# Chunked attention and two MoE layers on one core: inputs laid out by the host, scores and attention values as 64x64 matmuls

## The chip, the cores and the metric

The kernel is one program on one core of a Trainium2 chip. The metric is the device time in microseconds of one execution. Everything that the host does to its arrays before and after the launch is outside that time.

## The reference

```python
# attention: q, k, v are [8 batches, 8 heads, 576, 64]; chunks of 64 positions attend within themselves
scores = 0.125 * q_c @ k_c.T                    # [64, 64] for each batch, head, chunk
attn = exp(scores - max); attn /= sum(attn) + 1e-9
out = attn @ v_c
x = out.transpose(0, 2, 1, 3).reshape(4608, 512)
# layer 1: d_ff 2048, ELU;   layer 2: d_ff 1536, gated
h = x @ w_in;  y = where(h > 0, h, exp(min(h, 0)) - 1) @ w_out
z = (sigmoid(y @ w_gate) * (y @ w_val)) @ w_out2
```

All arrays are fp32. 8 x 9 chunks x 8 heads give 576 small attention problems.

## The kernel before

**Tiles.** The 576 positions are 9 tiles of one chunk (`TILES`). A tile holds this chunk of all 8 batches: 512 tokens, in 4 groups (`GROUPS`) of 128. A group is two batches (c = 0, 1) of 64 tokens each, with 8 heads in 4 pairs (a), each pair with e = 0, 1.

**The two layers.** Layer 1 runs over the 9 tiles, then layer 2 over the 9 tiles. Both keep their weights in SBUF, split into a rounded part and the rest, so that a product is three fp32r matmuls (function `three`, L705 to L709, the matmul itself in L708). A tile of layer 1 has 16 blocks "up" and 16 "down" in the order of `blocks`, each of 12 matmuls of 128x128 by 512. Each block is a slot t = 0 to 31.

**Attention within layer 1.** While layer 1 works on tile n, the attention of tile n+1 is fitted behind the blocks of certain slots. For group g it is: transposes of q and k on VectorE in slot 6g (`transpose_q` L501, `transpose_k` L507), scores on TensorE, the row maximum and the exponential in slot 6g+2 (`score` L668, `shift_scores` L514, `exp_scores` L326), the division in slot 6g+3 (`normalise` L523), the transposes of the probabilities on TensorE and their copies in slot 6g+5 (`turn_probs` L679, `copy_probs_T` on both ScalarE L330 and VectorE L539), and the product with v in slot 6g+7 (`attend` L686, copied out by `stage_x` L335). Every engine walks through its slots in program order.

The scores of the two batches of a group are separate: k is stored with zeros (`k_T`, the two heads of a pair on different partitions), so one matmul has 128 contraction rows, 64 stationary columns and 128 moving ones. The probabilities are a 128x128 block per head with zeros off the diagonal (`probs`), so there are 8 transposes a group, and `attend` again has 128 rows, 64 stationary columns and 128 moving ones. These are plain fp32: `score` and `attend` have 8 calls a group each, and the trace shows two matmuls for each call (576 over the 36 groups).

**The start.** For tile 0 nothing of layer 1 is there to hide behind. The four groups of q, k and v are loaded by 12 pairs of DMAs (`load_first` L193), one of each kind from ScalarE's queue, the others from SP's. q and k are transposed on TensorE (`turn`, L656), copied to SBUF (`copy_first` L454, `copy_first_kT` L622), and the groups follow each other in a written order (L816 to L829). The first two up blocks are done in two halves (`project_up_first` L721), and tile 0 places its attention slots 3 later (`LATER`).

**Loads and stores.** SP issues all others in one program order: `load_qkv` (16 DMAs for q, 16 for k and 8 for v a tile), the weights (`load_w1`, `load_w2`), the layer 1 result to a scratch tensor in DRAM and back (`store_y`, `load_y`), and the output. The output of the last tile leaves in four DMAs, one for each group, in L291 to L294:

```python
for g in range(GROUPS):
    sp.wait_ge((z_evac_act, z_evac_dve)[g % 2], GROUPS // 2 * (TILES - 1) + g // 2 + 1)
    sp.dma_start(out_v[:, g, bass.ts(TILES - 1, CHUNK), :], z_rows[:, g, :]).then_inc(z_stored, 16)
```

There `out_v` has the dimensions (c, g, s, m), so that the destination of one of these is 2 x 64 rows of 512 numbers.

Of the kernel before, what the change touches and what calls it, by code (L numbers as in the profile page):

```python
# [6 lines left out]
def attention_moe_program(nc, q, k, v, w_in, w_out, w_gate, w_val, w_out2, y_scratch, out):  # L31
# [6 lines left out]
    BATCH, HEADS, SEQ, HD = q.shape  # L38
    CHUNK = 64
    TILES = SEQ // CHUNK  # L40
    TOK = BATCH * CHUNK
    GROUPS = TOK // P
    PAIRS = HEADS // 2
    DM = HEADS * HD
    KT = DM // P
    FB1 = w_in.shape[1] // P
    FB2 = w_gate.shape[1] // P
# [24 lines left out]
    Q_AT, K_AT, S_AT, P_AT, O_AT = at(0), at(0), at(2), at(5), at(7)  # L72
# [3 lines left out]

    w_in_v = w_in.rearrange("(k p) f -> p k f", p=P)
    w_gate_v = w_gate.rearrange("(k p) f -> p k f", p=P)
    w_val_v = w_val.rearrange("(k p) f -> p k f", p=P)
    out_v = out.rearrange("(g c s) m -> c g s m", c=2, g=GROUPS)  # L80

    ctx = ExitStack()
    with ctx:
# [16 lines left out]
        QUAD = 32  # L100
        qk_in = nc.alloc_sbuf_tensor_at("qk_in", [P, 2, GROUPS, DM], F32, offset=arena_at + 4 * 2 * BLK1 * FB1)
        q_in, k_in = qk_in[:, 0], qk_in[:, 1]
        assert 2 * BLK1 * FB1 + 2 * GROUPS * DM <= ARENA and HD == 2 * QUAD and CHUNK == 2 * QUAD

# [8 lines left out]
        q_T = sb("q_T", [P, PAIRS, P])  # L113

        k_T = sb("k_T", [P, PAIRS, 2, 2, CHUNK])
        expd = sb("expd", [P, HEADS, CHUNK])

        probs_both = sb("probs_both", [P, 2, HEADS, P])
        probs, probs_T = probs_both[:, 0], probs_both[:, 1]

        z_rows = probs_both[:, :, :, :].rearrange("p a h k -> p (a h k)").rearrange("p (g m) -> p g m", g=GROUPS)
        rowmax = sb("rowmax", [P, HEADS])
        rowsum = sb("rowsum", [P, HEADS])
        rowsum_eps = sb("rowsum_eps", [P, HEADS])
        rowinv = sb("rowinv", [P, HEADS])
# [3 lines left out]
        bank = [ctx.enter_context(nc.psum_tensor(f"bank{n}", [P, 512], F32)) for n in range(8)]  # L129
        UP_BANK, VAL_BANK = 4, 6  # L130


        first_q_loaded = [sem(f"first_q_loaded{g}") for g in range(GROUPS)]
        first_k_loaded = [sem(f"first_k_loaded{g}") for g in range(GROUPS)]
        q_loaded = [sem("q_loaded0"), sem("q_loaded1")]
        k_loaded = [sem("k_loaded0"), sem("k_loaded1")]
# [5 lines left out]
        id_zeroed, id_ready, zeroed, table_in = sem("id_zeroed"), sem("id_ready"), sem("zeroed"), sem("table_in")  # L142
# [3 lines left out]
        q_turned, k_turned = sem("q_turned"), sem("k_turned")  # L146
        qT_ready, kT_ready = sem("qT_ready"), sem("kT_ready")
# [32 lines left out]

        def wait(eng, semaphore, count):

            if not isinstance(count, int) or count > 0:
                eng.wait_ge(semaphore, count)

        def chunk_rows(src, tile, g, c):

            return src[2 * g + c, :, bass.ts(tile, CHUNK), :].rearrange("h s d -> s h d")

        def half_room(dst, c):  # L190
            return dst[c * CHUNK:(c + 1) * CHUNK, :].rearrange("p (h d) -> p h d", h=HEADS)

        def load_first(eng, g, c):  # L193

            eng.dma_start(half_room(q_in[:, g, :], c), chunk_rows(q, 0, g, c)).then_inc(first_q_loaded[g], 16)
            eng.dma_start(half_room(k_in[:, g, :], c), chunk_rows(k, 0, g, c)).then_inc(first_k_loaded[g], 16)
            eng.dma_start(half_room(v_rows[:, g, :], c), chunk_rows(v, 0, g, c)).then_inc(v_loaded[g], 16)
# [4 lines left out]
        def _(sp):  # L202
            def load_blocks(src, dst, tile, duo, semaphore):


                heads = src.rearrange("b (a e) s d -> e (b a) s d", e=2)
                n = 2 * 2 * PAIRS
                for e in range(2):
                    for t in range(2):
                        room = dst[(2 * e + t) * QUAD:(2 * e + t + 1) * QUAD, 2 * duo:2 * duo + 2, :].rearrange(  # L210
                            "p g (x r d) -> p (g x) r d", r=2, d=QUAD)
                        for r in range(2):
                            rows = heads[e, n * duo:n * (duo + 1), bass.ds(tile * CHUNK + r * QUAD, QUAD), t * QUAD:(t + 1) * QUAD]
                            sp.dma_start(room[:, :, r, :], rows.rearrange("x p d -> p x d")).then_inc(semaphore[duo], 16)

            def load_qkv(tile, duo):
                before = GROUPS * (tile - 1) + 2 * duo + 2
                sp.wait_ge(qT_ready, before)
                load_blocks(q, q_in, tile, duo, q_loaded)
                sp.wait_ge(kT_ready, 2 * before)  # L220
                load_blocks(k, k_in, tile, duo, k_loaded)
                for g in (2 * duo, 2 * duo + 1):
# [35 lines left out]
            for g in range(1, GROUPS):  # L258
                for c in range(2):
                    load_first(sp, g, c)  # L260
# [603 lines left out]
```

## Time and profile before

| | us |
|---|---|
| median of 3 runs | 1841.25 |
| lowest, highest | 1841.02, 1841.81 |
| span of the profiled execution, first to last instruction | 1839.6 |
| TensorE busy in it | 1798.8 (98%) |
| VectorE, ScalarE, GpSimd busy | 810.8, 468.0, 81.4 |
| DMA, mean over the span | 41 GB/s |

The profiled execution is known by its span alone. The span leaves out what lies around the program: the median is 1.65 us above it. PE is TensorE's matmuls, PEld its weight loads, DVE VectorE, ACT ScalarE, POOL GpSimd, SP the engine that issues most DMAs; a q behind a name is that engine's sequencer. L708 is line 708 of the kernel.

### The profile page before, as it was taken

How to read it: one execution, taken by the hardware profiler on the slowest of the kernel's cores; microseconds unless marked ns; L12 is line 12 of the kernel's file. 1: busy time of each engine (PE TensorE's matmuls, PEld its weight loads, DVE VectorE, ACT ScalarE, POOL GpSimd, SP SyncE). 2: the span in 40 equal slices, each digit the busy share in tenths (PEclk: the TensorE clock that was granted, in tenths of full speed). 3: DMA queues.
4: the chain of work that ended last, by engine and by line, in shares of the span. 5: the costliest groups of instructions: out<-in, count | busy, mean ns of one | idle time of the engine just before them, and what ended most of it. 6: DMA issues, size and time to landing. Idle time of an engine off the chain costs nothing.

```text
span 1839.6 us, 22440 instructions
## 1 busy us (share of the span) xinstructions
PE 1798.8 (98%) x8840; PEld 1474.7 (80%) x8840; DVE 810.8 (44%) x1287; ACT 468.0 (25%) x758; POOL 81.4 (4%) x34
## 2 busy tenths in 40 slices
PE   7999999999999999999999999999999999999995
PEld 5778888888888888888888888888888888888884
DVE  6767676666757676765641212121212212121211
ACT  4332232323232322323342212121211111121210
POOL 2320000000000000000332000000000000000000
PEclk9999999999999999999999999999999999999997
DMA  9604040211304040202240101000010101010000
GB/s 197 153 6 87 7 81 11 58 33 35 56 0 91 0 86 6 57 0 80 86 131 1 46 1 46 0 19 27 0 46 0 46 0 46 0 46 0 23 0 23
DMA packets 214277, 74.88 MB, mean 41 GB/s; under 512 B 183272, under 2 KB 203752, under 8 KB 211944
## 3 DMA queue, kind: packets, MB, share of 16 engines
q1 hardware_dynamic: 212664, 74.08, 17.2%
q10 hardware_dynamic: 1584, 0.39, 0.1%
q8 instruction: 20, 0.33, 0.1%
q14 instruction: 9, 0.07, 0.0%
HBM read 55.57 MB, written 18.87 MB: 40 GB/s over the span
## 4 chain that ended last, share of the span: by engine, by line
PE 94%; DVE 3%; ACT 1%; DMA 0%; SPq 0%; issue 0%; ACTq 0%
PE bank L708 88%; PE bank L692 2%; PE bank L683 2%; PE bank L675 2%; DVE act L576 1%; DVE probs_both L535 1%; ACT act_hi L362 0%; DVE rowsum_eps L528 0%; DVE act L578 0%; DMA qk_in<-in_q 0%; DVE act_lo L580 0%; ACT act L356 0%; DVE rowsum L526 0%; ACT weights L320 0%; DVE act L568 0%; PE bank L658 0%
## 5 line engine op out<-in xcount | busy, mean ns | idle before, releaser
L708 PE MATMUL bank<-x_hi,weights 128*128 128x512 f32 x2864 | 887.3, 391 | 1.2 <-DVE act L578 1.2
L708 PEld LDWEIGHTS bank<-x_hi,weights 128*128 128x128 f32 x2864 | 535.3, 188 | 116.2 <-issue 5.5
L708 PE MATMUL bank<-x_lo,weights 128*128 128x512 f32 x1432 | 557.6, 389 | 0.0
L708 PE MATMUL bank<-act_hi,weights 128*128 128x512 f32 x1152 | 361.7, 395 | 0.5 <-DVE act_lo L580 0.5
L708 PEld LDWEIGHTS bank<-x_lo,weights 128*128 128x128 f32 x1432 | 269.0, 188 | 56.2
L708 PE MATMUL bank<-weights,act_hi 128*128 128x512 f32 x864 | 266.1, 389 | 0.0
L602 DVE TENSOR_TENSOR act<-act,bank 128x512 f32<-128x512 f32 x108 | 74.2, 687 | 417.6 <-PE bank L708 413.6
L708 PEld LDWEIGHTS bank<-act_hi,weights 128*128 128x128 f32 x1152 | 211.7, 188 | 47.6 <-issue 5.5
L708 PE MATMUL bank<-act_lo,weights 128*128 128x512 f32 x576 | 224.5, 390 | 0.0
L708 PEld LDWEIGHTS bank<-weights,act_hi 128*128 128x128 f32 x864 | 162.2, 188 | 33.7
L416 ACT ACTIVATE act_hi<-act 128x512 fp32r<-128x512 f32 x108 | 68.3, 632 | 456.5 <-PE bank L708 395.9
L604 DVE TENSOR_TENSOR act_lo<-act,act_hi 128x512 fp32r<-128x512 f32 x108 | 77.0, 713 | 235.2 <-ACT act_hi L416 235.2
L708 PE MATMUL bank<-weights,act_lo 128*128 128x512 f32 x432 | 168.1, 389 | 0.0
L580 DVE TENSOR_TENSOR act_lo<-act,act_hi 128x512 fp32r<-128x512 f32 x144 | 99.7, 692 | 145.6 <-ACT act_hi L362 145.6
L356 ACT ACTIVATE act<-act 128x512 f32<-128x512 f32 x144 | 90.9, 631 | 277.0 <-DVE act L568 277.0
L362 ACT ACTIVATE act_hi<-act 128x512 fp32r<-128x512 f32 x144 | 91.0, 632 | 270.2 <-DVE act L578 178.7
L568 DVE TENSOR_SCALAR act<-bank 128x512 f32<-128x512 f32 x144 | 99.1, 688 | 90.8 <-PE bank L708 88.8
L708 PEld LDWEIGHTS bank<-act_lo,weights 128*128 128x128 f32 x576 | 108.2, 188 | 22.9
L407 ACT ACTIVATE act<-bank 128x512 f32<-128x512 f32 x108 | 64.4, 596 | 202.8 <-PE bank L708 202.8
L578 DVE SCALAR_TENSOR_TENSOR act<-bank,act 128x512 f32<-128x512 f32 x144 | 99.6, 692 | 4.9
L576 DVE TENSOR_SCALAR act<-act 128x512 f32<-128x512 f32 x144 | 78.0, 541 | 43.6 <-ACT act L356 39.8
L708 PEld LDWEIGHTS bank<-weights,act_lo 128*128 128x128 f32 x432 | 81.1, 188 | 16.8
(55 smaller groups left out, 793.1 us busy)
## 6 DMA issues: line engine op xcount, KB each, us to landing
y_scratch<-stage SPq DMA_DIRECT2D x9, 1024.0 KB, 4.3
stage<-y_scratch SPq DMA_DIRECT2D x9, 1024.0 KB, 9.1
v_rows<-in_v SPq DMA_DIRECT2D x71, 128.0 KB, 2.9
qk_in<-in_q SPq DMA_DIRECT2D x128, 64.0 KB, 2.5
qk_in<-in_k SPq DMA_DIRECT2D x128, 64.0 KB, 2.4
out<-probs_both SPq DMA_DIRECT2D x16, 512.0 KB
raw<-in_moe_w_out SPq DMA_DIRECT2D x28, 256.0 KB, 5.4
raw<-in_moe_w_in SPq DMA_DIRECT2D x16, 256.0 KB, 5.5
```

Source lines behind the costliest of these rows:

```text
L356: nc.scalar.activation(act32[:, f % 2, :], act32[:, f % 2, :], ACT.Exp).then_inc(elu_exp, 1)
L362: nc.scalar.activation(act_hi[:, f % 2, :], act32[:, f % 2, :], ACT.Copy).then_inc(g_hi_ready, 1)
L407: nc.scalar.activation(act32[:, f % 2, :], bank[UP_BANK + f % 2][:, :], ACT.Sigmoid).then_inc(sig_done, 1)
L416: nc.scalar.activation(act_hi[:, f % 2, :], act32[:, f % 2, :], ACT.Copy).then_inc(a_hi_ready, 1)
L568: nc.vector.tensor_scalar(half, pre[:, :], 0.0, None, ALU.min).then_inc(min_done, 1)
L576: nc.vector.tensor_scalar(half, half, -1.0, None, ALU.add).then_inc(elu_less1, 1)
L578: nc.vector.scalar_tensor_tensor(half, pre[:, :], 0.0, half, ALU.max, ALU.add).then_inc(g_ready, 1)
L580: nc.vector.tensor_tensor(act_lo[:, f % 2, :], half, act_hi[:, f % 2, :].bitcast(F32), ALU.subtract).then_inc(g_lo_ready, 1)
L602: nc.vector.tensor_tensor(half, half, bank[VAL_BANK + f % 2][:, :], ALU.mult).then_inc(a_ready, 1)
L604: nc.vector.tensor_tensor(act_lo[:, f % 2, :], half, act_hi[:, f % 2, :].bitcast(F32), ALU.subtract).then_inc(a_lo_ready, 1)
L675: last = nc.tensor.matmul(dst[half, a * P:(a + 1) * P], q_T[:, a, half], k_T[:, a, c, :, :].rearrange("p e s -> p (e s)"), start=True, sto ...
L708: last = nc.tensor.matmul(dst, stationary, moving, start=start and j == 0, stop=stop and j == 2)
```

## The change

The host now passes four arrays: q and k side by side and already transposed for each tile and group (`qk`, head dimension of batch c on partitions 64c to 64c+63), v in the rows of SBUF, and each weight block in the rows of SBUF. It also puts the output, which the kernel now writes as (tile, partition, group x column), back in order. The weights are the same and so is what the layers compute. Every load and store has 128 rows, one for each partition.

```diff
+        qk_in = nc.alloc_sbuf_tensor_at("qk_in", [P, GROUPS, 2, HEADS, CHUNK], F32, offset=...)
-        k_T = sb("k_T", [P, PAIRS, 2, 2, CHUNK])
-        probs_both = sb("probs_both", [P, 2, HEADS, P])
+        probs = sb("probs", [P, PAIRS, 2, CHUNK])
+        probs_T = sb("probs_T", [P, PAIRS, 2, CHUNK])
+        z_rows = v_rows
+        # left(duo), right(duo): columns 0:256 and 256:512 of two neighbouring banks, [P, 2, 256]
+        ATTN_DUO = 3
+        FIRST_DUO = (3, 1, 0, 3)

 # SP
+            def load_qkv(tile, groups):
+                for g in groups:
+                    sp.wait_ge(scores_done, GROUPS * (tile - 1) + g + 1)
+                    load_qk(sp, tile, g)
+                    sp.wait_ge(attn_done, GROUPS * (tile - 1) + g + 1)
+                    load_v(sp, tile, g)
+            for g in range(GROUPS):
+                load_qk(sp, 0, g)
+            for f in range(W1_AHEAD):
+                load_w1(f)                       # one DMA of 512 KB, was two
+            load_qkv(1, EARLY)
...
-                sp.dma_start(out_v[:, g, bass.ts(TILES - 1, CHUNK), :], z_rows[:, g, :]).then_inc(z_stored, 16)
+                sp.dma_start(out[TILES - 1, :, g * DM:(g + 1) * DM], z_rows[:, g, :]).then_inc(z_stored, 16)

 # ScalarE: all of the transposed probabilities in one copy; the start
+            for g in range(GROUPS):
+                load_v(act, 0, g)
...
             for g in range(GROUPS):
                 exp_scores(0, g)
-                if g == 0:
-                    copy_first(1)
-                else:
-                    copy_first_probs_T(g - 1)
-                    if g + 1 < GROUPS:
-                        copy_first(g + 1)
+                if g >= 1:
+                    copy_probs_T(0, g - 1, left(FIRST_DUO[g - 1]))

 # VectorE
-                transpose_q(tile, Q_AT[t])
-                transpose_k(tile, K_AT[t])
-                copy_probs_T(tile, P_AT[t], bank[6])
-                for c in range(2):
-                    half = slice(c * CHUNK, (c + 1) * CHUNK)
-                    nc.vector.tensor_tensor(probs[half, :, half], expd[half, :, :], ...)
+                nc.vector.tensor_tensor(probs[:, :, :, :], expd[:, :, :, :], ...)

 # TensorE
+            def score(g, dst):
                 for a in range(PAIRS):
                     for c in range(2):
+                        for e in range(2):
+                            rows = slice(c * CHUNK, (c + 1) * CHUNK)
+                            last = nc.tensor.matmul(dst[e * CHUNK:(e + 1) * CHUNK, c, a * CHUNK:(a + 1) * CHUNK],
+                                                    qk_in[rows, g, 0, 2 * a + e, :], qk_in[rows, g, 1, 2 * a + e, :], ...)
+            def turn_probs(tile, g, dst):
+                for a in range(PAIRS):
+                    last = nc.tensor.transpose(dst[:, a // 2, (a % 2) * P:(a % 2 + 1) * P],
+                                               probs[:, a, :, :].rearrange("p c s -> p (c s)"), identity[:, :])
+            def attend(tile, g, dst):
+                pe.wait_ge(id_ready, 1)
                 for a in range(PAIRS):
+                    for c in range(2):
+                        for e in range(2):
+                            h, rows = 2 * a + e, slice(c * CHUNK, (c + 1) * CHUNK)
+                            last = nc.tensor.matmul(dst[e * CHUNK:(e + 1) * CHUNK, c, a * CHUNK:(a + 1) * CHUNK],
+                                                    v_rows[rows, g, h * HD:(h + 1) * HD], probs_T[rows, a, e, :], ...)
+                # attention(): ahead of score(), a wait for x_staged of the group before
+                # moe1_tile(): ahead of the block of slot 6g+2, a wait for qk_loaded[g]
-            turn_first(0, bank[4], bank[5])
-            score(0, 0, bank[6])
-            turn_first(1, bank[4], bank[5])
-            score(0, 1, bank[3])
+            for g in range(GROUPS - 1):
+                pe.wait_ge(qk_loaded[g], 16)
+                score(g, left(FIRST_DUO[g]))
             for g in range(GROUPS):
+                turn_probs(0, g, left(FIRST_DUO[g]))
+                if g + 2 >= GROUPS:
                     project_up_first(g + 2 - GROUPS, 0, GROUPS // 2)
+                attend(0, g, right(FIRST_DUO[g]))
+                if g == 1:
+                    pe.wait_ge(x_lo_ready, 1)
+                    pe.wait_ge(qk_loaded[GROUPS - 1], 16)
+                    score(GROUPS - 1, left(FIRST_DUO[GROUPS - 1]))
```

Both matmuls of the attention now have 64 contraction rows (64c and up), 64 stationary columns (written to PSUM partitions 64e and up) and 64 moving ones; there are 16 calls a group of each. The batches c = 0 and 1 go to two banks.

## Rows read from the trace of the kernel before

**Rows 1.** Page, first part: busy us (share of the span) xinstructions, TensorE.
```profile
PE 1798.8 (98%) x8840; PEld 1474.7 (80%) x8840; DVE 810.8 (44%) x1287; ACT 468.0 (25%) x758; POOL 81.4 (4%) x34
```
**Rows 2.** Chain of waits, whole span: start us, us, what xinstructions.
```profile
325.62 24.70 PE bank L708 x108
...
426.26 24.70 PE bank L708 x108
...
930.13 887.03 PE bank L708 x3912
```
**Rows 3.** Busy time by stretch: a tile of layer 1, then the end.
```profile
core 0: us, PE busy (x) PEld busy (x) DVE busy (x) ACT busy (x) POOL busy (x), PEclk, DMA share, GB/s
140.80:241.40 100.60, 100.60 (x546) 81.58 (x545) 67.58 (x115) 29.70 (x50) 0.00 (x0) 1.00 0.21 43
...
1825.00:1839.20 14.20, 0.00 (x0) 0.00 (x0) 0.00 (x0) 0.00 (x0) 0.00 (x0) 0.50 0.13 50
```
**Rows 4.** Groups by shape, whole span: xcount | busy us, mean ns | idle before.
```profile
L511 DVE STREAM_TRANSPOSE k_T<-qk_in 64x512 f32<-64x512 f32 x64 | 43.8, 684 | 1.0
...
L675 PE MATMUL bank<-k_T,q_T 128*64 128x128 f32 x576 | 41.1, 287 | 2.9 <-ACT k_T L458 1.1 <-DVE k_T L625 0.9 <-DVE k_T L511 0.7
L692 PE MATMUL bank<-probs_both,v_rows 128*64 128x128 f32 x576 | 39.4, 279 | 1.7 <-ACT probs_both L465 1.4 <-issue 0.3
L683 PE MATMUL bank<-identity,probs_both 128*128 128x128 f32 x288 | 39.4, 282 | 5.4 <-DVE probs_both L535 5.2
...
L504 DVE STREAM_TRANSPOSE q_T<-qk_in 128x512 f32<-128x512 f32 x32 | 22.5, 703 | 0.0
```
**Rows 5.** Timeline of TensorE in steady layer 1: start us, us, then the instructions.
```profile
610.37 0.39 PE L708 MATMUL bank<-act_lo,weights 128*128 128x512 f32 x1
610.69 1.09 PE L675 MATMUL bank<-k_T,q_T 128*64 128x128 f32 x16
611.71 0.73 PE L708 MATMUL bank<-x_hi,weights 128*128 128x512 f32 x2
612.29 0.39 PE L708 MATMUL bank<-x_lo,weights 128*128 128x512 f32 x1
...
620.01 1.03 PE L683 MATMUL bank<-identity,probs_both 128*128 128x128 f32 x8
620.80 0.71 PE L708 MATMUL bank<-act_hi,weights 128*128 128x512 f32 x2
```
**Rows 6.** Chain of waits in the first 80 us.
```profile
5.21 5.69 DMA qk_in<-in_q
10.95 1.99 PE bank L658 x8
12.96 0.68 DVE k_T L625
...
15.42 0.70 DVE probs_both L535
```
**Rows 7.** Timeline of TensorE, entry into layer 1.
```profile
37.26 1.19 PE L730 MATMUL bank<-x_hi,weights 128*128 128x256 f32 x8 [0.79 <-ACT x_hi L445]
...
41.60 0.73 PE L708 MATMUL bank<-x_hi,weights 128*128 128x512 f32 x2 [1.24 <-DVE act L578]
...
50.72 1.09 PE L675 MATMUL bank<-k_T,q_T 128*64 128x128 f32 x16 [0.66 <-DVE k_T L511]
...
62.81 1.97 PE L683 MATMUL bank<-identity,probs_both 128*128 128x128 f32 x8 [2.59 <-DVE probs_both L535]
64.43 1.20 PE L708 MATMUL bank<-x_hi,weights 128*128 128x512 f32 x2
```
**Rows 8.** Timeline at the end: SP's last issues, VectorE's last copy.
```profile
1815.83 9.74 SPq L293 DMA_DIRECT2D out<-probs_both  x4
...
1817.19 0.69 DVE L652 COPY probs_both<-bank 128x512 f32<-128x512 f32 x1 [0.60 <-PE bank L708]
```
**Rows 9.** DMA issues by line: xcount, KB each, median us to landing.
```profile
y_scratch<-stage SPq DMA_DIRECT2D x9, 1024.0 KB, 4.3
...
v_rows<-in_v SPq DMA_DIRECT2D x71, 128.0 KB, 2.9
```

More of the change, by code:

```diff
@@ L37, in attention_moe_program @@
     P = 128
[L38 to L42, printed above, removed]
+    TILES, GROUPS = v.shape[0], v.shape[1]
+    DM = v.shape[3]
+    CHUNK = HD = P // 2
+    TOK = GROUPS * P
+    HEADS = DM // HD
     PAIRS = HEADS // 2
-    DM = HEADS * HD
     KT = DM // P
-    FB1 = w_in.shape[1] // P
-    FB2 = w_gate.shape[1] // P
+    FB1, FB2 = w1.shape[0], w2.shape[0]
     SCALE = float(HD) ** -0.5
@@ L202, in _ @@
         def _(sp):
[L203 to L222, printed above, removed]
+            def load_qkv(tile, groups):
+                for g in groups:
+                    sp.wait_ge(scores_done, GROUPS * (tile - 1) + g + 1)
+                    load_qk(sp, tile, g)
                     sp.wait_ge(attn_done, GROUPS * (tile - 1) + g + 1)
-                    for c in range(2):
-                        sp.dma_start(half_room(v_rows[:, g, :], c), chunk_rows(v, tile, g, c)).then_inc(v_loaded[g], 16)
+                    load_v(sp, tile, g)
             def store_y(tile):
@@ L419, in evacuate_z @@
                 act.wait_ge(z_done, FB2 * (tile + 1))
-                wait(act, z_stored, 32 * tile)
+                wait(act, z_stored, 16 * tile)
                 for g in range(GROUPS // 2):
@@ L588, in evacuate_z @@
                 dve.wait_ge(z_done, FB2 * (tile + 1))
-                wait(dve, z_stored, 32 * tile)
+                wait(dve, z_stored, 16 * tile)
                 for g in range(GROUPS // 2, GROUPS):
@@ L655, in _ @@
         def _(pe):
-            def turn(rows, dst):
-                for a in range(PAIRS):
-                    last = nc.tensor.transpose(dst[:, a * P:(a + 1) * P], rows[:, a * P:(a + 1) * P], identity[:, :])
-                return last
-            def turn_first(g, q_dst, k_dst):
-                pe.wait_ge(first_q_loaded[g], 32)
-                turn(q_in[:, g, :], q_dst).then_inc(q_turned, 1)
-                pe.wait_ge(first_k_loaded[g], 32)
-                turn(k_in[:, g, :], k_dst).then_inc(k_turned, 1)
@@ L760, in moe1_tile @@
                 for t, (kind, f, before) in enumerate(blocks(FB1)):
+                    slot = t - LATER if first else t
+                    if slot in S_AT and not last:
+                        pe.wait_ge(qk_loaded[S_AT[slot]], 16 * (tile + 2))
                     if kind == "up":
@@ L767, in moe1_tile @@
                     if not last:
-                        attention(tile + 1, t - LATER if first else t)
+                        attention(tile + 1, slot)
             def gate_val_block(tile, f, first):
```

264 lines of the change are left out of this document (96 added, 168 removed).

## The prediction

> **What bounds the kernel now.** I read the page's first part, then the chain of waits, then the busy times by stretch, then the groups by shape and the timelines around the places that the change touches. TensorE is busy 98% of the span [rows 1]. The chain of waits is TensorE's own matmul line over long pieces, among them one of 887 us without a break [rows 2], and in a steady tile of layer 1 TensorE is busy 100.60 of 100.60 us, with VectorE at 68 and ScalarE at 30 [rows 3]. So from about 66 us to the last matmul near 1817 the time is the sum of TensorE's instructions. Work removed from VectorE, ScalarE or the DMA queues is worth nothing there. Three stretches are different: the start, where engines wait for each other until 37.3 us; the first tile, where TensorE waits at 50.7 and 62.8 us [rows 7]; and the end. There all engines are idle over 14.2 us while the DMA engines are 13% busy at 50 GB/s [rows 3]. The last copy ends at 1817.9 [rows 8], and the span goes on to 1839.6.
>
> **A, the end.** The four last stores have 2 x 64 rows each as their destination, and 0.13 of the DMA engines is 2 of 16. So 1 MB is moved by two of them. The changed stores have 128 rows on both sides. A store of 1 MB with 128 rows lands in 4.3 us, a load of 128 KB with rows in 2.9 [rows 9], and each of the four is 256 KB, with three of them already issued before the last copy ends. I take 3.4 us after 1817.9, that is 1821.3 instead of 1839.6: -18.3 us (bounds: -17, where it takes 4.3 or a little more, and -18.8, where it takes 2.9). The Trainium skill's page "DMA: Bandwidth & Descriptors", section "Why a DMA increments its semaphore by 16 and not by 1", says that a DMA runs on the largest number up to 16 that divides the outermost size on both sides: 2 before, 16 after; with that rule the stores are spread over eight times as many engines.
>
> **B, the turning of the probabilities.** Eight transposes take TensorE from 620.01 to 620.80 and delay the next matmuls a little, together 0.87 us or 109 ns each [rows 5]. There are four instead of eight, of the same shape. 32 groups lie in the TensorE-bound part: 32 x 4 x 0.109 = -13.9 us. The bounds are -13.9 and -11, if the entry into the transposes has a fixed part of 0.1 us.
>
> **C, scores and values.** The row before a score starts at 610.37 and the third matmul behind it at 612.29. That is 1.92 us, of which three of the block's own matmuls are 0.68 (24.70 us for 108 makes 0.228 each, [rows 2]). So a score slot costs TensorE 1.24 us: 16 matmuls starting over 1.02 us (64 ns each), and 0.2 for going into the other tiling and out [rows 5]. `attend` has the same shape and count [rows 4]. The change makes 32 matmuls of 64 columns out of 16 of 128, so the columns streamed are the same 2048, and the two changes of tiling stay. What a matmul of 64 columns costs no row shows. From below: if all four 64x64 quarters work at once, where now two column halves do, half of 1.02 goes, -0.51 a slot. From above: if a small matmul with its weight load costs as much as today's 64 ns, 32 of them take 2.05, +1.03 a slot. I take the columns as what counts, since the 128-column matmuls of a transpose, with twice the stationary columns, take 109 ns and these 64: the time follows the size of the operands, not the number of instructions. For the doubled number of instructions I add 0.09 a slot (35 ns a matmul instead of 32). 64 slots: +5.8 us, with the bounds -33 and +66. This is by far the widest term.
>
> **D, the start.** The chain of waits of the first 80 us begins with the load of the second group's q (until 10.90) and then goes through things that are gone: three pieces of TensorE turning q and k (the first 1.99 us, the other two about 1), three copies of k on VectorE (0.68 each), and four second halves of the division (0.70 each) [rows 6]. Together they are 4 + 2 + 2.8 = 8.8 us. The loads of q and k shrink from 16 to 4, so that the second group no longer waits until 10.9, but what is late next is VectorE's own chain of reductions, at about 4 us a group. Tile 0's score also needs the first half megabyte, which with v beside it I expect at about 5 us (1 MB takes 4.3, [rows 9]); before, it started at 8.6. I take -9 us for the entry at 37.26 [rows 7]. Bounds: -5, if the weights' rounding or their loads are late next, and -13.
>
> **E, the first tile.** TensorE stands 0.66 us at 50.72 for the transposed k and 2.59 us at 62.81 for the probabilities; after the second stall eight transposes take 1.97 us instead of 1.03 and the next matmuls are slow as well [rows 5, 7], the lower of the clock's two levels, about 1.5 us in all. VectorE's chain up to 62.81 loses a transposition of q (0.70) and two of k (0.68 each) [rows 4] and one half of the division, 2.8 us, so the second stall should be gone, and the first with it. Of 4.7 us I take -4 (bounds -6, with the small later stalls of this kind, and 0, if the earlier start finds the weights late).
>
> **F, at nothing.** VectorE's transposes and one of two copies of the probabilities in the steady tiles (-2.8 us a group and more) lie beside a TensorE that never waits. ScalarE copies all of the probabilities alone now, one instruction. The new waits: `score` of a group waits for the values of the group before to be copied out. That copy can start when `attend` ends in slot 6g+1, and a whole block of 12 matmuls (2.7 us) lies ahead of the score, against about 1.5 us for the exponential and the copy ahead of it on ScalarE. If this cover were gone, it would cost up to 0.5 us a group. The wait for q and k ahead of the block stands a tile, 100 us, after the scores that free the buffer; SP issues far fewer DMAs than before. If it were late, all of layer 1 would be queued behind it on TensorE. The loads of w2 as one DMA are covered in the same way, by 8 tiles.
>
> **Sum** against the span of the profiled execution: 1839.6 - 18.3 - 13.9 + 5.8 - 9 - 4 = 1800.2, and with the 1.65 us around the span 1801.9. I predict 1802 us.
>
> **Rivals.**
> *Small matmuls cost as much as large ones (A1).* A matmul is bound by its instruction and its weight load, not by 64 columns. For it: no row shows one starting less than about 55 to 64 ns after another on average, and a weight load of 64 columns comes with each. Against it: the transposes' 109 ns. Each slot would take 2.05 instead of 1.02. Without C the rest is -45.2 us, so this gives 1841.25 - 45.2 + 66 = 1862, slower than before. The point from which it decides is 64 x (32p - 1.02) = 45.2, p = 54 ns a matmul. The skill's page "TensorE: Matmul & The Clock Gate", section "Wait — 56ns, not 53.3ns?", has such a bound, about 62 ns a matmul where the instructions are decoded in software, and another of about 25 ns in any case. By the first the time would be 1858, by the second 1783; the row with 16 matmuls over 1.02 us does not exclude the first clearly. Chance 0.14 for a price above 54 ns, and 0.15 for one between 38 and 54 ns, which gives 1810 to 1841.
> *Four quarters at once.* Now two column halves can overlap; with row halves as well and different banks, a slot could lose 0.51: 1841.25 - 45.2 - 33 = 1763. Against it: the two passes of an fp32 product go to the same quarter one after the other and in order, and the next product is the other column half, as before. Chance 0.08.
> *The end stays.* If the slow end is due to the DRAM side or the wait for all stores, A is lost and the time is 1820. The 13% speak against it. Chance 0.05.
>
> **Numbers.** The forecast has 0.58, with its own range 1792 to 1812. Of the middle case 0.11 lie on the fast side, 0.02 within 0.2% (3.7 us, about what a measurement of this kernel can tell from no change) and 0.02 above. Faster: 0.58 + 0.11 + 0.08 + 0.05 = 0.82; same 0.02; slower 0.14 + 0.02 = 0.16. The range from 1780 to 1852 leaves out most of the four-quarter case and the upper part of the first rival.
>
> **What would show it.** A: SP's last issues short, DMA share far above 0.13 and the span ending 3 to 4 us behind the last copy. B: transposes x4 of 0.43 us between blocks. C: the start of the 32 matmuls to the next L708 row, 1.0 to 1.2 us; 2 us and a tile of layer 1 longer than 100.6 would be the first rival, 0.5 the second. With C as forecast, a tile takes 100.6 - 1.7 + 0.7 = 99.6 us. D: the first half-blocks of layer 1 at about 28 us. E: no gap in front of the turning in the first tile. The forecast is wrong if a tile of layer 1 takes over 102 us or the entry is later than 32 us.

## The result and the profile after

The changed kernel takes 1772.49 us (median of 4 runs, 1772.39 to 1773.0) against 1841.13 us before (now of four runs): a ratio of 0.963, interval 0.961 to 0.964. The prediction was 1802 us with a range from 1780 to 1852. The direction was right, the size was not, and the time lies 7.5 us below the low end.

The profiled execution has a span of 1769.9 us instead of 1839.6, so 69.7 us less. The first part of the page, TensorE's line and then the other engines (busy us, share of the span, instructions), answers to [rows 1]:

```profile
PE 1749.9 (99%) x9816; PEld 1433.6 (81%) x9816; DVE 705.8 (40%) x1116; ACT 462.1 (26%) x747; POOL 81.2 (5%) x34
```

TensorE has 976 instructions more (+1152 small matmuls less the transposes that went) and is busy 48.9 us less. It bounds the kernel as before. The chain of waits over the whole span (start us, us, what), to be held against [rows 2]:

```profile
298.43 24.71 PE banks L580 x108
...
394.27 24.71 PE banks L580 x108
...
878.97 887.03 PE banks L580 x3912
```

The 24.71 us pieces are unchanged in length (L580 is what L708 was), and so is the long piece of 887.03 us. What changed is their distance: a tile of layer 1 lasts 394.27 - 298.43 = 95.84 us, where [rows 2] give 100.64. The long piece begins 51.2 us earlier. Of the 69.7 us, then, 51.2 were gained before 879 us and 18.5 behind the long piece, at the end.

Busy time by stretch, one tile of layer 1 and then the end (columns as in [rows 3]):

```profile
132.10:227.94 95.84, 95.84 (x657) 77.48 (x657) 54.86 (x95) 29.75 (x50) 0.00 (x0) 1.00 0.13 45
1766.00:1769.80 3.80, 0.00 (x0) 0.00 (x0) 0.69 (x1) 0.00 (x0) 0.00 (x0) 1.00 0.68 229
```

TensorE is busy 95.84 of 95.84 us, so none of the new waits holds it up. At the end the DMA engines are 68% busy at 229 GB/s, where [rows 3] have 13% and 50 GB/s, and the stretch from the last matmul to the end shrank from 22.4 to 3.9 us.

Inside a group, the chain of waits in steady layer 1:

```profile
323.14 0.62 PE banks L543 x32
323.76 8.39 PE banks L580 x36
332.16 0.44 PE banks L550 x4
332.60 5.49 PE banks L580 x24
338.09 0.62 PE banks L562 x32
```

L543 is the score, L550 the turning of the probabilities, L562 the values. And TensorE's timeline around the score, for [rows 5]:

```profile
322.75 0.39 PE L580 MATMUL banks<-x_lo,weights 128*128 128x512 f32 x1
323.07 0.69 PE L543 MATMUL banks<-qk_in 64*64 64x64 f32 x32
323.69 0.73 PE L580 MATMUL banks<-x_hi,weights 128*128 128x512 f32 x2
324.26 0.40 PE L580 MATMUL banks<-x_lo,weights 128*128 128x512 f32 x1
```

From 322.75 to 324.26 are 1.51 us, less three of the block's own matmuls (0.68): the slot costs 0.83 us, where the same working on [rows 5] gave 1.24. The 32 small matmuls start within 0.47 us (the 0.62 of the chain include 0.15 of leaving the tiling). That is 15 ns each on average. In the single records of the trace they start four at a time within 20 ns, and the next four 58 ns later (107 ns after the first four).

Where the 69.7 us came from, each worked out from these rows:

| step | measured | predicted |
|---|---|---|
| A, the end (22.4 to 3.9) | -18.5 | -18.3 |
| B, turning: 8 x 4 groups x (0.87 - 0.44) | -13.9 | -13.9 |
| C, scores and values: 8 tiles x 4.80 = 38.4, less B | -24.5 | +5.8 |
| D, first half-blocks of layer 1 at 26.1 instead of 37.3 | -11.2 | -9 |
| E, rest of the first tile: 51.2 - 11.2 - 38.4, what is left | -1.6 | -4 |

The start, timeline of TensorE, for [rows 6] and [rows 7] (in brackets the idle time ahead of an instruction and what ended it):

```profile
4.71 1.13 PE L543 MATMUL banks<-qk_in 64*64 64x64 f32 x32 [4.71 <-DMA qk_in<-in_qk]
...
26.09 1.19 PE L602 MATMUL banks<-x_hi,weights 128*128 128x256 f32 x8 [0.81 <-ACT x_hi L385]
...
30.43 0.73 PE L580 MATMUL banks<-x_hi,weights 128*128 128x512 f32 x2 [1.24 <-DVE act L473]
...
50.88 1.12 PE L550 MATMUL banks<-identity,probs 128*128 128x128 f32 x4 [2.98 <-DVE probs L441]
```

The first score starts at 4.71. TensorE waits 2.98 us for the probabilities until 50.88; the prediction had this stall gone.

### The profile page after: what moved, and what is told of

The parts are those of the page before. It is cut to its first block, busy times and chain, and to the rows that moved or that the text cites. A ratio compares the mean times of both kernels' runs of the same rounds, so it can differ in the third digit from the quotient of the medians.

```text
span 1769.9 us, 23443 instructions
## 1 busy us (share of the span) xinstructions
PE 1749.9 (99%) x9816; PEld 1433.6 (81%) x9816; DVE 705.8 (40%) x1116; ACT 462.1 (26%) x747; POOL 81.2 (5%) x34
## 4 chain that ended last, share of the span: by engine, by line
PE 96%; DVE 3%; ACT 1%; DMA 0%; issue 0%; ACTq 0%
PE banks L580 92%; PE banks L562 1%; PE banks L543 1%; DVE act L471 1%; PE banks L550 1%; DVE act L473 0%; ACT act_hi L302 0%; ACT act L296 0%; DVE act_lo L475 0%; ACT weights L264 0%; DVE act L463 0%; DMA qk_in<-in_qk 0%; DVE rowsum_eps L436 0%; PE banks L602 0%; DVE probs L441 0%
## 5 line engine op out<-in xcount | busy, mean ns | idle before, releaser
L580 PE MATMUL banks<-x_hi,weights 128*128 128x512 f32 x2864 | 887.1, 391 | 1.2 <-DVE act L473 1.2
L580 PEld LDWEIGHTS banks<-x_hi,weights 128*128 128x128 f32 x2864 | 535.2, 188 | 113.3 <-DVE act L473 1.4
L580 PE MATMUL banks<-x_lo,weights 128*128 128x512 f32 x1432 | 557.8, 390 | 0.0
L580 PE MATMUL banks<-act_hi,weights 128*128 128x512 f32 x1152 | 362.0, 395 | 0.5 <-DVE act_lo L475 0.5
L580 PEld LDWEIGHTS banks<-x_lo,weights 128*128 128x128 f32 x1432 | 269.1, 188 | 56.3
L580 PE MATMUL banks<-weights,act_hi 128*128 128x512 f32 x864 | 266.0, 389 | 0.0
L580 PEld LDWEIGHTS banks<-act_hi,weights 128*128 128x128 f32 x1152 | 211.6, 188 | 44.7 <-DVE act_lo L475 0.9
L580 PE MATMUL banks<-act_lo,weights 128*128 128x512 f32 x576 | 224.9, 391 | 0.0
L580 PEld LDWEIGHTS banks<-weights,act_hi 128*128 128x128 f32 x864 | 162.2, 188 | 33.8
L580 PE MATMUL banks<-weights,act_lo 128*128 128x512 f32 x432 | 168.0, 389 | 0.0
L580 PEld LDWEIGHTS banks<-act_lo,weights 128*128 128x128 f32 x576 | 108.1, 188 | 23.4
L580 PEld LDWEIGHTS banks<-weights,act_lo 128*128 128x128 f32 x432 | 81.1, 188 | 16.8
```

What stands on the lines that cost most here:

```text
L580: last = nc.tensor.matmul(dst, stationary, moving, start=start and j == 0, stop=stop and j == 2)
```

## The experiments

The question was first why a score with twice as many matmuls costs a third less, then whether A and B are what they seem, then what holds the first tile back, and last whether what was found makes a faster kernel.

**1. The order of the quarters.** A small matmul uses one quarter of the array: rows 64c, columns 64e. Theory 1: four quarters work at once. Theory 2: a small matmul is simply cheap, wherever it lies. The work stays the same; only the order of the loops changes, in the score and in the values.

```diff
 # one_quarter: score                     # attend
-for a in range(PAIRS):                   -for a in range(PAIRS):
-    for c in range(2):                   -    for c in range(2):
-        for e in range(2):               +for c in range(2):
+for c in range(2):                       +    for a in range(PAIRS):
+    for e in range(2):                             for e in range(2):
+        for a in range(PAIRS):
```

> The changed kernel with only the order of the 16 calls altered: the scores go through one 64x64 quarter of the array after the other (four calls each), the product with v alternates between the two column halves of one row half. Theory 1 (matmuls in different quarters overlap, four at a time in the changed kernel, where a set of four starts about every 58 ns): the 32 matmuls of a score start over 32 x 58 = 1.87 us instead of 0.47, those of the product with v over 16 x 58 = 0.94 us; 1.87 us more a group, 60 us over 32 groups, about 1832 us. Theory 2 (a matmul with 64 rows and 64 columns is simply that short, in any order): both stay at 0.47 us, 1772 us.

```diff
 # row_halves: score                      # attend
-for a in range(PAIRS):                    for a in range(PAIRS):
-    for c in range(2):                   -    for c in range(2):
-        for e in range(2):               -        for e in range(2):
+for e in range(2):                       +    for e in range(2):
+    for a in range(PAIRS):               +        for c in range(2):
+        for c in range(2):
```

> The changed kernel with only the order of the calls altered: the scores alternate between the two row halves and stay in one column half for eight calls; the product with v goes through all four quarters, but with the row half changing first. Theory 1 (any two quarters overlap): scores 16 x 58 = 0.94 us, product with v unchanged at 0.47; 15 us more, about 1788 us. Theory 1b (only column halves overlap, and row halves gain nothing): scores 1.87 us and the product with v 0.94, about 1832 us. Theory 2 (order does not count): 1772 us.

Measured, in one run each: 1811.32 us for the first (span 1808.6, +38.7, for a forecast of 60) and 1782.5 us for the second (span 1780.0, +10.1, for 15). The chain of waits of the kernel that goes through one quarter after the other:

```profile
339.27 1.47 PE banks L543 x32
...
349.13 0.44 PE banks L550 x4
...
355.06 0.91 PE banks L562 x30
```

and of the one with row halves as the inner loop:

```profile
327.42 0.91 PE banks L543 x30
...
342.65 0.62 PE banks L562 x32
```

The same 32 matmuls take 1.47 us with eight in a row on one quarter, 0.91 with two quarters taking turns, and 0.62 with four. In the changed kernel one quarter receives 8 matmuls in 0.47 us, 58 ns each; with one quarter at a time the score would be 32 x 58 ns = 1.87 us and a slot's +1.40. It was +0.85, as the next quarter begins beside the fifth matmul of eight. The single records show it: the fifth of the first quarter starts at 339.480, the first of the second quarter at 339.486, and the other three of the first follow at 339.538, 339.597 and 339.655. The two later changes of quarter look the same, and so does the change of column half in the second kernel (fifth 327.633, next 327.639), in all scores of tiles 1 to 8. So theory 1 holds in kind and theory 2 falls; both sizes were forecast too high because a strict order was assumed. The second kernel's inner loop alternates row halves for both products: its values cost the 0.62 of the changed kernel, so the order in which four quarters come round doesn't matter, and its score, with the two row halves alone, costs 0.91, as much as the values with the two column halves in the first kernel. Row halves overlap as column halves do. Sizes: 32 x (0.85 + 0.29) = 36 of the 38.7, and 32 x 0.29 = 9.3 of the 10.1.

**2. The same in the kernel before.** Was there an overlap of column halves that I had only supposed?

```diff
-for a in range(PAIRS):
-    for c in range(2):
+for c in range(2):
+    for a in range(PAIRS):
```

> The kernel before with only the order of the score's calls altered: all four of one column half, then all four of the other, instead of alternating. Theory 1 (the two column halves overlapped in the kernel before): the 16 matmuls start over 16 x 107 = 1.7 us instead of 0.87, 0.85 us more a group over 32 groups, 27 us, about 1868 us. Theory 2 (a matmul of 128 columns takes 54 ns by itself): no change, 1841 us.

1856.09 us in one run, +17.1 beside one run of the kernel before on the same chip. The chain of waits:

```profile
329.69 1.02 PE bank L692 x16
...
355.41 1.51 PE bank L675 x16
```

L692 is the untouched `attend`, L675 the score with its halves one after the other: +0.49 us, which 32 times makes 15.7 us. The halves did overlap before. The forecast was 27: here too the second half begins beside the fifth matmul of the first (355.832 and 355.838 in the single records, and the same in the other scores), with three of the first still to come. A slot of before had two parts of the array at work, one of after has four.

**3. How far the overlap reaches.** Each quarter gets two calls in a row instead of one, that is four matmuls.

```diff
-for a in range(PAIRS):
-    for c in range(2):
-        for e in range(2):
+for a2 in range(0, PAIRS, 2):
+    for c, e, a in [(c, e, a2 + x) for c in range(2) for e in range(2) for x in range(2)]:
```

> The changed kernel with the score's calls in twos: two calls (four matmuls, each call being two) for one quarter, then two for the next, and so on. Theory (a matmul for another quarter may start although up to about three earlier ones still wait for their own quarter, as the run with one quarter after the other showed, where the next quarter began beside the fifth of eight): from the score to the next block 0.8 to 0.9 us instead of 0.62, 6 to 9 us in all, 1779 to 1782 us. Rival (strict order, a matmul only starts once all before it have started): 1.5 us, 28 us more, about 1800 us.

1774.92 us in one run, span 1772.6. The chain:

```profile
324.36 0.69 PE banks L543 x30
```

0.69 instead of 0.62, below the 0.8 to 0.9 that I expected. Here each quarter has only three waiting behind the one that runs, and nothing holds up the next quarter: the first matmuls on fresh quarters start 13 ns apart (7 in the changed kernel, with half as many matmuls between them). The fourth quarter's first so starts while nine of the other three wait. One count fits this run and the three with eight in a row: a part of the array has room for three waiting matmuls behind the one that runs, and a fourth holds up everything behind it. That is read from the order of the starts; no run has five or six in a row to try it.

**4. Twice the turning.** Each transposition of the probabilities is done twice, so that there are eight again.

```diff
-for a in range(PAIRS):
+for a in list(range(PAIRS)) * 2:
     last = nc.tensor.transpose(dst[:, a // 2, ...], probs[:, a, :, :]..., identity[:, :])
```

> The changed kernel with the four transposes of the probabilities issued twice, so that their number is again eight. If their price is simply 109 ns each: 0.435 us more in each of 32 groups, 13.9 us, and under 2 us at the start: 1786 to 1788 us. If there is a fixed part in entering them, less.

1784.97 us in one run, span 1783.2, +13.3. The chain:

```profile
337.44 0.87 PE banks L550 x8
```

0.87 us as in [rows 5], and +13.3 where B is 13.9. The time is a little under the forecast's 1786 to 1788. The price in the chain is as predicted, 0.43 us for four more, with no fixed part for entering.

**5. The end, put in and taken out.** In the changed kernel the last stores get a destination whose outermost size is 2 again; in the kernel before each last store is cut into two of 64 rows.

```diff
 # the changed kernel, 2 x 64 rows
-sp.dma_start(out[TILES - 1, :, g * DM:(g + 1) * DM], z_rows[:, g, :])
+sp.dma_start(out[TILES - 1, :, g * DM:(g + 1) * DM].rearrange("(s c) m -> c s m", c=2), z_rows[:, g, :])
 # the kernel before, two of 64 rows
-sp.dma_start(out_v[:, g, bass.ts(TILES - 1, CHUNK), :], z_rows[:, g, :])
+for c in range(2):
+    sp.dma_start(out_v[c, g, bass.ts(TILES - 1, CHUNK), :], z_rows[c * CHUNK:(c + 1) * CHUNK, g, :])
```

> The changed kernel with only the last four stores altered: their destination is again 2 x 64 rows that cannot be joined (even rows for one batch, odd for the other). Theory (the end was slow because two DMA engines carried all): 18.5 us more, 1791 us, DMA share 0.13 at the end. Rival (the end became short for another reason, such as longer runs in DRAM or other buffers): 1772.5 us.

> The kernel before with only the last four stores altered: each is split into two stores of 64 rows, nothing is laid out by the host. Theory (the outermost size of 2 sets the number of engines): 18 us less, 1823 us. Rival (the host's layout is needed): 1841 us. With eight issues instead of four on one queue the gain may be 1 to 2 us smaller.

1790.3 us (ratio 0.973, 0.971 to 0.975) for the first, +17.8 against the changed kernel; 1824.32 us (ratio 0.991, 0.989 to 0.993) for the second, -16.2 against the kernel before. Busy time by stretch at the end of the first (the last two columns are the share of the DMA engines and GB/s):

```profile
1768.00:1780.00 12.00, 0.00 (x0) 0.00 (x0) 0.00 (x0) 0.00 (x0) 0.00 (x0) 0.57 0.13 51
```

and of the second:

```profile
1817.80:1823.00 5.20, 0.00 (x0) 0.00 (x0) 0.37 (x1) 0.00 (x0) 0.00 (x0) 0.92 0.77 179
```

The outermost size alone brings the 13% back, and the kernel before gets rid of it without any other part of the change. This agrees with the rule of the Trainium skill, "DMA: Bandwidth & Descriptors", section "Why a DMA increments its semaphore by 16 and not by 1". The second gains 16.2 us, which is 2.3 short of A. SP's issues in it:

```profile
1816.12 4.99 SPq L294 DMA_DIRECT2D out<-probs_both  x8
```

The last of the eight is issued at 1821.1, 2.9 us behind the last copy (1818.2); in the changed kernel the last of four is issued 0.4 us behind it. So the missing 2.3 us are most likely the eight issues instead of four; no run tries that alone.

**6. Score and values side by side.** If a slot has a fixed part for going into the tiling of 64x64 and out of it, putting a group's values directly ahead of the next group's score saves one of the two. The waits are moved with it: the copy of the values and the shift of the scores wait for each other's matmuls.

```diff
-S_AT, P_AT, O_AT = at(2), at(5), at(7)
+S_AT, P_AT, O_AT = at(2), at(5), {SPACING * g + (8 if g + 1 < GROUPS else 7): g for g in range(GROUPS)}
 # ScalarE, stage_x
+if g + 1 < GROUPS:
+    act.wait_ge(scores_done, GROUPS * tile + g + 2)
 # VectorE, ahead of shift_scores
+if S_AT[t]:
+    dve.wait_ge(x_staged, GROUPS * (tile - 1) + S_AT[t])
 # TensorE, ahead of score
-wait(pe, x_staged, GROUPS * (tile - 1) + S_AT[t])
+if S_AT[t] == 0:
+    wait(pe, x_staged, GROUPS * (tile - 1))
```

> The changed kernel, with the product with v of groups 0 to 2 moved one slot later and directly ahead of the next group's score, so that TensorE goes into the 64x64 tiling once for both; ScalarE copies the values out once that score is done, and VectorE starts on the scores after that copy. If going in and out costs about 0.35 us a slot (slot 0.84 us, of which 0.47 are starts of matmuls): 24 times 0.35, 8 us less, 1764 us. If the price belongs to each product, not to the change of tiling: 1772.5 us. If the later scores come late for the division and the transposes: slower than 1772.

1762.94 us (ratio 0.958, 0.956 to 0.960), 9.6 less than the changed kernel. The chain:

```profile
337.86 0.62 PE banks L566 x32
338.49 0.47 PE banks L547 x32
```

The values (L566) and the score (L547) follow each other, and the second of them costs 0.47, the 32 starts alone. 24 places were joined, 0.40 us each by the time; by the tile, which lasts 94.68 us instead of 95.84 with three places joined, it is 0.39. The Trainium skill, "TensorEngine Tiling (Array Packing)", has under its key properties that a change of the tiling drains TensorE. The run agrees in that the price belongs to the change and not to the products, and it is about 0.4 us in and out.

**7. The first tile.** E had two stalls and slow matmuls go; the second stall and the slow matmuls stayed (granted clock 0.55 from 50.9 to 54.3 us, mostly the 1.2 GHz level, after TensorE had stood still for 2.98 us). The timeline of VectorE ahead of it, in the changed kernel:

```profile
38.16 1.67 DVE L471 TENSOR_SCALAR act<-act 128x512 f32<-128x512 f32 x1 [0.70 <-ACT act L296]
...
47.10 0.68 DVE L434 TENSOR_REDUCE rowsum<-expd 128x8 f32<-128x512 f32 x1
47.82 2.04 DVE L436 TENSOR_SCALAR rowsum_eps<-rowsum 128x8 f32<-128x8 f32 x1
49.89 0.20 DVE L438 RECIPROCAL rowinv<-rowsum_eps 128x8 f32<-128x8 f32 x1
```

The -1 of the ELU at 38.16 takes 1.67 us, where 0.43 is its median in the tiles behind, and an addition to 8 numbers a partition takes 2.04 us, 0.17 or so elsewhere. The addition ends at 49.86, and GpSimd has an instruction that ends at 49.83 (one from 37.16 to 39.55 stands beside the -1), its timeline:

```profile
47.48 2.35 POOL L249 TENSOR_TENSOR weights<-raw,weights 128x1024 fp32r<-128x1024 f32 x1 [2.76 <-ACT weights L260]
```

In the kernel before, GpSimd has an instruction of 2.39 us from 48.33 on, and VectorE transposed k beside it, its timeline:

```profile
49.17 1.40 DVE L511 STREAM_TRANSPOSE k_T<-qk_in 64x512 f32<-64x512 f32 x2
50.60 0.43 DVE L576 TENSOR_SCALAR act<-act 128x512 f32<-128x512 f32 x1
...
59.01 2.07 DVE L528 TENSOR_SCALAR rowsum_eps<-rowsum 128x8 f32<-128x8 f32 x1
```

The theory: a transposition runs on beside GpSimd, while the -1 and the small sum wait for GpSimd's whole instruction. So the time of the removed transposes was lost again to the wait of the -1 that they had covered (0.43 us behind them, 1.67 without). The wait of the small sum is not new: it took 2.07 us in the kernel before too. The Trainium skill speaks of this kind of wait, "SBUF — State Buffer", section "SBUF: two separate sides": some forms of VectorE's instructions and GpSimd's share a port pair that one holds for its whole instruction; the ends at 49.86 and 49.83 agree. Three kernels try it in three ways. The first has the sum of the small numbers as one of two tensors, and, in the ELU, the maximum taken while ScalarE works, so that one instruction stands behind the exponential and not two (new tiles and semaphores are left out here).

```diff
-nc.vector.tensor_scalar(rowsum_eps, rowsum, EPS, None, ALU.add)
+nc.vector.tensor_tensor(rowsum_eps, rowsum, eps_tile, ALU.add)
 nc.vector.tensor_scalar(half, pre, 0.0, None, ALU.min)
+nc.vector.tensor_scalar(relu32, pre, 0.0, None, ALU.max)
-nc.vector.tensor_scalar(half, half, -1.0, None, ALU.add)
-nc.vector.scalar_tensor_tensor(half, pre, 0.0, half, ALU.max, ALU.add)
+nc.vector.scalar_tensor_tensor(half, half, -1.0, relu32, ALU.add, ALU.add)
```

> The changed kernel without the two operations of VectorE of the form tensor_scalar from SBUF to SBUF: the small sum with 1e-9 adds a tile instead, and the ELU takes max(h, 0) from PSUM while ScalarE has the exponential, and then exp - 1 + max in one instruction. Theory (in the first tile these two instructions wait until GpSimd's subtraction beside them has ended, 0.2 to 2.0 us and 0.4 to 1.7 us): they lose this wait, the gap of 3.4 us in front of the transposes at 51 us shrinks to under 1 us and the slow stretch behind it goes: 4 to 6 us less, 1767 to 1769 us. Rival (VectorE's chain is as long without GpSimd, the instructions that replace them wait as well): 1772 us.

1768.42 us (ratio 0.961, 0.959 to 0.963), -4.1. VectorE's timeline:

```profile
46.06 2.07 DVE L439 TENSOR_TENSOR rowsum_eps<-rowsum,eps_tile 128x8 f32<-128x8 f32 x1
```

The sum waits as before, to 48.13, and GpSimd's instruction beside it ends at 48.12. So the wait is not one of the form "tensor and number" alone, and that the time lies in the forecast's range does not bear out its theory. What became shorter is the chain of the ELU: the stall of TensorE shrinks from 2.98 to 1.66 us, and the four transposes behind it take 0.66 instead of 1.12 and are followed by matmuls of the usual length, with the granted clock at 1.00 (49.1 to 52.0 us) instead of 0.55. From the start of these transposes to the start of the seventh matmul behind them it is 1.88 us instead of 3.31. So of the 4.1 us, 1.3 are the stall and 1.4 the clock.

The second spreads the 8 sums to every other number in memory.

```diff
-rowsum_eps = sb("rowsum_eps", [P, PAIRS, 2])
+rowsum_eps = sb("rowsum_eps", [P, PAIRS, 2, 2])[:, :, :, 0]
```

> The changed kernel with the result of the small sum with 1e-9 (8 numbers a partition) written to every second number instead of side by side. The sum of two tiles waited for GpSimd just as the sum with a constant did. Theory (VectorE waits for GpSimd's whole instruction where it works in its fast mode for contiguous SBUF operands or has two SBUF inputs): with a stride and one input the 2.04 us at 48 us become about 0.2, the gap in front of the transposes shrinks from 3.4 to about 1.5 us and the slow stretch goes: 2 to 4 us less, 1769 us. Rival (every instruction of VectorE from SBUF to SBUF waits): 1772.5 us.

1772.71 us (ratio 0.963, 0.961 to 0.964), no change, so the theory is wrong. VectorE's timeline:

```profile
48.39 2.04 DVE L436 TENSOR_SCALAR rowsum_eps<-rowsum 128x8 f32<-128x8 f32 x1
```

The third cuts GpSimd's instruction into eight of 128 columns.

```diff
-nc.gpsimd.tensor_tensor(lo1(f, 0, BLK1), raw1(f, 0, BLK1), hi1(f, 0, BLK1).bitcast(F32), ALU.subtract).then_inc(w1_lo_ready, 1)
+for at in range(0, BLK1, P):
+    last = nc.gpsimd.tensor_tensor(lo1(f, at, P), raw1(f, at, P), hi1(f, at, P).bitcast(F32), ALU.subtract)
+last.then_inc(w1_lo_ready, 1)
```

> The changed kernel with GpSimd's subtraction of a block of layer 1's weights cut into eight of 128 columns. Theory (VectorE waits for the end of one GpSimd instruction): every wait is at most about 0.4 us, the gap in front of the transposes shrinks by 1.5 us or more, at 33 and 38 us VectorE gains up to 1 us each: 3 to 5 us less, 1768 to 1769 us. Rivals: the eight take so much longer than 2.4 us that the weights come late, slower than 1772.5; or VectorE waits for all eight in turn, 1772.5.

1768.06 us (ratio 0.960, 0.959 to 0.962), -4.4. GpSimd's timeline:

```profile
45.25 4.06 POOL L250 TENSOR_TENSOR weights<-raw,weights 128x128 fp32r<-128x128 f32 x8 [0.89 <-ACT weights L261]
```

and VectorE's:

```profile
45.58 0.17 DVE L437 TENSOR_SCALAR rowsum_eps<-rowsum 128x8 f32<-128x8 f32 x1
```

The sum takes 0.17 us in the midst of GpSimd's eight pieces, and the stall ahead of the transposes is gone. GpSimd pays for it: 4.06 us for the eight, 2.4 in one. So what VectorE waits for is one whole instruction of GpSimd, and its length is the cause.

**8. All of it.** The joined slots, the ELU's maximum ahead, GpSimd's eighths (and the spread sums, which do nothing) in one kernel.

> Values and next score joined in one stay in the 64x64 tiling, the ELU's shorter chain, the small sum with a stride, and GpSimd's subtraction in eighths, all together. If the gains of the joined slots (9.6 us) and of the first tile (4 to 6 us) add up: 1757 to 1759 us. If they meet in the first tile: 1760 us or more.

1756.54 us (1756.38 to 1756.84; ratio 0.954, 0.952 to 0.956), span 1754.7: 16 us less than the changed kernel and 84.8 less than the one before. The three gains by themselves add up to 9.6 + 4.1 + 4.4 = 18.1, so those that shorten the first tile most likely overlap by some 2 us. It is faster than both kernels.

## Why the prediction was wrong, by its steps

**What bounds the kernel** was read rightly: TensorE's instructions from the first tile to the last matmul. Nothing that left VectorE or the queues in steady tiles moved the time.

**A** was right: -18.5 for -18.3. The last copy ends at 1766.7 and the span at 1769.9, 3.2 us later, for 3.4 taken. Experiment 5 shows the cause from both sides.

**B** was right, -13.9 for -13.9: four transposes in 0.44 us, eight in 0.87 (experiment 4).

**C is the step that failed**, -24.5 for +5.8, a miss of 30.3 us and nearly all of it: 1802 less 30.3 is 1771.7. The columns streamed were taken as what counts, with the two column halves overlapping as before. The 64 ns that it set against the transposes' 109 were 109 too, with two at a time: it compared an average over two halves with the time of one. What counts is how many columns one part of the array gets in turn. Before, each of two halves streamed 8 x 128 columns; now each of four quarters streams 8 x 64, at 58 ns a matmul, beside the others. The transposes' 109 ns for 128 columns fit the first (8 x 109 = 0.87 us, which is 1.02 less 0.15 of the tiling) and 58 ns the second (0.47 us, which is 0.62 less 0.15). So 0.40 us a slot went, and the slot is 0.83 instead of 1.24 us. That was the rival "four quarters at once", whose 1763 us were nearer than the forecast. I gave it 0.08 for one reason, that the two passes of an fp32 product go to the same quarter one behind the other and in order, and its second half, the order, is false. With passes that start strictly in order the second pass would hold up the next quarter's first: 16 products x 58 ns = 0.93 us, and 0.47 were measured. A matmul for a free quarter starts ahead of one that waits (experiment 1 shows it without any assumption on the passes). The rival itself halved all of 1.02 a slot and so gave 33 us, 8.5 too much, since the change of tiling in it did not shrink.

Could [rows 5] have shown it? In the kernel before, the two passes of one product went to one column half, and the 16 matmuls took 64 ns each. Started strictly in order, each second pass would have waited 109 ns for the first of its half, and only the first of the next half would have run beside it: 8 x 109 = 0.87 us for 16. If both halves run freely it is 8 x 109 as well. So the length of this row could not tell the two apart for two halves, and it was no evidence for the order that I took from it; for four quarters the two part, at 0.93 and 0.47 us. But the single records behind the row could. The 16 start in pairs 7 ns apart from the first pair on, here the matmuls of L675 in the first 50 ns (busy time by stretch):

```profile
core 0: us, PE busy (x), PEclk, DMA share, GB/s
610.67:610.72 0.05, 0.03 (x2) 1.00 0.00 0
```

With a strict order and the two passes one behind the other, the first would have started alone.

The Trainium skill's page "TensorE: Matmul & The Clock Gate" bears on this twice. Section "Part 3: Packing small matmuls — row/col tiling" has small matmuls in different row and column parts run together, with which the 15 ns a matmul agree; it also has them start and end in the order of the program, with which the starts of experiment 1 do not agree (a new quarter's first ahead of three earlier matmuls), nor 0.47 us for 0.93; here the measurement decides. In section "Wait — 56ns, not 53.3ns?" there is a floor of about 25 ns from one start to the next, from which the prediction made 1783 us (its sum gives 1782); the average of 15 ns a start here is below it.

**The first rival, 1862 us,** needed over 54 ns for each of 32 small matmuls on end. They took 15. Even with one quarter at a time they took 41 (1.32 us by 32), because of the early begin of the next.

**D** was right in kind and inside its bounds, -11.2 for -9. The terms named, TensorE's turns and VectorE's copies of k and second halves, are absent from the chain of the start; the first score began at 4.7 where 5 was taken. The wait for the second group's q until 10.9, which has no price among the 8.8 us, is gone as well: the only load in the new chain ends at 4.58. That this makes the other 2 us is not shown.

**E** had the mechanism half: -1.6 for -4, and its second stall did not go. It took 2.8 us off VectorE's chain. From the entry into layer 1 to the turning that waits it was 25.55 us (37.26 to 62.81) and is 24.79 (26.09 to 50.88), so 0.76 went, the half of the division. The 2.1 us of transposes gave nothing back: from the ELU's minimum ahead of them to its maximum behind them it was 3.11 us (47.95 to 51.06) and is 3.10 (36.77 to 39.87). They had stood partly beside ScalarE's exponential and partly covered a wait: the -1 of the ELU behind them took 0.43 us, and takes 1.67 without them, until GpSimd's instruction ends. The sum of 8 numbers waited before as well, 2.07 us against 2.04. The stall is 2.98 us instead of 2.59, most likely as TensorE has less to do ahead of it. Experiment 7 shows that the length of GpSimd's instruction sets these waits.

**F** was right: with all new waits in place TensorE is busy for 95.84 of 95.84 us.

## What to carry to other kernels

Small matmuls on the same engine are to be ordered so that neighbours fall on different quarters of the array, and those of one tiling are to stand together: here the first was worth 39 us and the second 10 of 1772. A store wants its 128 rows as the outermost size on both sides, not a 2 ahead of them, above all the last one (18 us). Where work is taken from VectorE beside GpSimd's long instructions, look for the wait that this work was covering (1.2 us here); shorter instructions on GpSimd cost it time and give VectorE its own back.

## What the runs showed of the hardware that I had not expected

- 32 matmuls of 64x64 on four quarters start within 0.47 us, 15 ns each on average. By order alone the same 32 take 0.62, 0.69, 0.91 or 1.47 us in the chain (four quarters in turn, four by twos, two in turn, one after the other).
- A matmul for a free part of the array gets past those that wait for a busy one. In three kernels that give a part eight in a row, the next part always begins about 6 ns behind the fifth of the eight, so with three waiting; with four in a row nothing is held up.
- Going into the 64x64 tiling and out again costs about 0.4 us among large matmuls (0.39 by the tile, 0.40 by the time).
- An addition to 8 numbers a partition on VectorE takes 0.17 us by itself and up to 2.07 beside one instruction of GpSimd, in either form (with a number or a tensor) and with the results next to each other or spread. Beside eight short ones it takes 0.17.
